# Moving the low half of the queries from GpSimd to VectorE, and the key copies ahead of the shifts, in an LSH attention kernel with two feed-forward stages

**Trace summary.** The page is one execution under the profiler, slowest core; times in us unless marked ns, Lnnn a source line. Parts: engine busy times, 40 slices in busy tenths (PEclk is TensorE's granted clock), DMA queues, the critical chain, the costliest instruction groups (busy, mean ns, idle before and its releaser), DMA issues.

```text
span 979.1 us, 16198 instructions
## 1 busy us (share of the span) xinstructions
PE 972.3 (99%) x5407; PEld 906.1 (93%) x5407; DVE 672.8 (69%) x1128; ACT 460.5 (47%) x851; POOL 430.8 (44%) x373
## 2 busy tenths in 40 slices
PE   8999999999999999999999999999999999999998
PEld 6999999999999999999989898998989889898997
DVE  8998898898946565475985656565565655656555
ACT  7888888897444343445543223223332232322321
POOL 5567779897474553744543313133131330413100
PEclk9999999999999999999999999999999999999999
DMA  6676766652001020010110101101002010010002
GB/s 155 167 180 178 183 167 168 179 154 69 22 22 65 1 64 22 22 45 20 39 49 22 44 22 44 43 21 43 21 22 64 21 43 21 21 65 21 22 21 109
DMA packets 50843, 65.12 MB, mean 67 GB/s; under 512 B 5360, under 2 KB 32672, under 8 KB 50800
## 3 DMA queue, kind: packets, MB, share of 16 engines
q1 hardware_dynamic: 50512, 64.29, 23.2%
q10 hardware_dynamic: 240, 0.20, 0.1%
q0 software_dynamic: 48, 0.10, 0.0%
HBM read 43.87 MB, written 3.19 MB: 48 GB/s over the span
## 4 chain that ended last, share of the span: by engine, by line
PE 97%; DVE 1%; DMA 1%; ACT 0%; issue 0%; ACTq 0%; SPq 0%; DVEq 0%
PE ps L1708 36%; PE ps L1731 27%; PE ps L1739 14%; PE ps L1657 7%; PE ps L1627 6%; PE ps L1638 6%; PE ps L1589 2%; DMA q_lo<-k_st 1%; DVE pT_lo L1180 0%; DVE prob L1173 0%; PE ps L1598 0%; PE ps L1834 0%; ACT L821 0%; DVE k_hi L1283 0%; ACTq L251 0%
## 5 line engine op out<-in xcount | busy, mean ns | idle before, releaser
L1708 PE MATMUL ps<-xq_hi,wu_hi 128*128 128x384 f32 x672 | 225.8, 336 | 0.0
L1708 PE MATMUL ps<-xq_lo,wu_hi 128*128 128x384 f32 x672 | 225.7, 336 | 0.0
L1708 PE MATMUL ps<-xq_hi,wu_lo 128*128 128x384 f32 x672 | 225.4, 335 | 0.0
L1392 DVE SCALAR_TENSOR_TENSOR acc<-ps,p_norm,acc 128x512 f32<-128x512 f32 x179 | 134.1, 749 | 98.6 <-PE ps L1731 98.1
L688 POOL TENSOR_TENSOR wu_lo<-wu_raw,wu_hi 128x768 fp32r<-128x768 f32 (+1 forms) x46 | 100.6, 2208 | 219.0 <-ACT wu_hi L894 219.0
L1731 PE MATMUL ps<-wd_hi,g_hi 128*128 128x512 f32 x382 | 150.1, 393 | 0.0
L1731 PE MATMUL ps<-wd_lo,g_hi 128*128 128x512 f32 x382 | 150.0, 393 | 0.0
L1731 PE MATMUL ps<-wd_hi,g_lo 128*128 128x512 f32 x382 | 149.0, 390 | 0.0
L1708 PEld LDWEIGHTS ps<-xq_hi,wu_lo 128*128 128x128 f32 x672 | 126.3, 188 | 4.3 <-DVE hb L1350 0.6
L1708 PEld LDWEIGHTS ps<-xq_lo,wu_hi 128*128 128x128 f32 x672 | 126.2, 188 | 4.2
L1708 PEld LDWEIGHTS ps<-xq_hi,wu_hi 128*128 128x128 f32 x672 | 126.3, 188 | 0.0
(11 more groups left out here) (135 smaller groups left out, 1743.4 us busy)
## 6 DMA issues: line engine op xcount, KB each, us to landing
wu_raw<-in_w SPq DMA_DIRECT2D x64, 128.0 KB, 2.6
wd_raw<-in_w SPq DMA_DIRECT2D x16, 512.0 KB, 3.4
q_raw<-in_qT SPq DMA_DIRECT2D x28, 192.0 KB, 3.5
k_raw<-in_kT SPq DMA_DIRECT2D x28, 192.0 KB, 3.4
wu_raw<-in_w_in SPq DMA_DIRECT2D x32, 128.0 KB, 2.4
wd_raw<-in_w_out SPq DMA_DIRECT2D x8, 512.0 KB, 3.6
v_raw<-in_vP SPq DMA_DIRECT2D x16, 192.0 KB, 2.8
inv_rows<-inv_dram SPq DMA_DIRECT2D x16, 192.0 KB, 3.2
```

Source lines behind the costliest of these rows:

```text
L1392: dve.scalar_tensor_tensor(out=part_of, in0=source, scalar=scale, in1=part_of, op0=ALU.mult, op1=ALU.add).then_inc(down_taken, 1)
L1708: mm = pe.matmul(to, w[:, wslot, k, :], x[:, xslot, k, :], start=start and k + m == 0, stop=k == 1 and m == 2, skip_group_check=not start)
```

**Starting point.**

- time, median of 3 runs (lowest to highest): 981.36 us (981.05 to 981.78)
- the profiled execution's own time: 980.96 us
- its span: 979.1 us
- PE, PEld busy: 972.3 us (99%), 906.1 us (93%)
- DVE, ACT, POOL busy: 672.8, 460.5, 430.8 us
- chain that ended last, by engine: PE 97%, DVE 1%, DMA 1%
- POOL L550 scaling in place, 128x768: 0.841 us each, 10 of them from 60 us on
- POOL L564 q_lo, 64x768: 1.843 us each, 11 of them from 60 us on
- POOL L578 k_st low half, 64x768: 1.846 us each
- DVE L1361, 384 wide: from PSUM; both operands in SBUF: 0.554 us; 0.839 us, mean

**Reference program.**

```python
# attention: 2 x 8 = 16 heads, 768 tokens, head_dim 64
q_bits = (einsum('bhsd,dk->bhsk', q, proj) > 0)          # 6 bits per token
k_bits = (einsum('bhsd,dk->bhsk', k, proj) > 0)
mask   = bucket(q_bits)[:, :, :, None] == bucket(k_bits)[:, :, None, :]
scores = (1 / sqrt(64)) * q @ k.T
scores = where(mask, scores, -1e9)
attn   = softmax(scores)                                 # divided by sum + 1e-9
x      = (attn @ v)            # transposed and reshaped to 1536 tokens x 512
h = x @ w_in;  g = h - tanh(h);  x = g @ w_out           # 512 -> 2048 -> 512
p = probs / (probs.sum(-1) + 1e-9)                       # 4 experts
out = sum over e of p[:, e] * (relu(x @ w1[e]) @ w2[e])  # 512 -> 1024 -> 512
```

**Patch.** For all heads from 2 on, GpSimd no longer scales the raw queries in place and no longer subtracts. It rounds `q_raw * QSCALE` straight into `q_hi`, and VectorE makes `q_lo = q_raw * QSCALE - q_hi` in one instruction in tile 4, behind the clamp of tile 5. GpSimd's rest of the keys does not wait for `q_lo` any more. In the first head VectorE's `rest_turned(h, 2)` moves ahead of the clamp. SP issues `spread_beside` before `shift_part`. Head 1 keeps the old way.

```diff
@@ sync: pair
+                        if exists(h + 2):
+                            spread_beside(h + 2, b)
                         if not at_zero(h):
                             shift_part(h - 1, 1 - b, it if b == 1 else it - 1)
-                        if exists(h + 2):
-                            spread_beside(h + 2, b)
@@ gpsimd
-                def q_scale(h):
-                    pool.wait_ge(q_loaded, 32 * h)
...
-                    raw = q_raw_of(h)
-                    pool.tensor_scalar(raw[:], raw[:], QSCALE, 1.0, ALU.mult, ALU.mult).then_inc(q_scaled, 1)
                 def q_round(h, b):
-                    pool.wait_ge(q_scaled, h)
+                    pool.wait_ge(q_loaded, 32 * h)
                     pool.wait_ge(score_full, QT * (h - 1))
-                    pool.tensor_scalar(q_hi[b][:], q_raw[:], 1.0, 1.0, ALU.mult,
+                    pool.tensor_scalar(q_hi[b][:], q_raw[:], QSCALE, 1.0, ALU.mult,
                                        ALU.mult).then_inc(q_hi_ready, 1)
-                def q_rest(h, b):
...
-                    pool.tensor_tensor(q_lo[b][0:D, :], q_raw_of(h)[0:D, :], q_hi[b][0:D, :].bitcast(F32),
-                                       ALU.subtract).then_inc(q_lo_ready, 1)
@@ gpsimd: k_rest
-                    pool.wait_ge(q_lo_ready, h + 1)
+                    if h == 1:
+                        pool.wait_ge(q_lo_ready, h + 1)
@@ gpsimd: pair
-                        if qt == 3 and not last:
-                            q_scale(h + 2)
                         if qt == 4 and not last:
                             q_round(h + 2, b)
                             k_round(h + 2, b)
                         if qt == 5 and not last:
-                            q_rest(h + 2, b)
                             k_rest(h + 2, b)
@@ vector
+                def q_rest(h, b):
+                    dve.wait_ge(q_hi_ready, h + 1)
+                    dve.scalar_tensor_tensor(out=q_lo[b][0:D, :], in0=q_raw[0:D, :], scalar=QSCALE,
+                                             in1=q_hi[b][0:D, :].bitcast(F32), op0=ALU.mult,
+                                             op1=ALU.subtract).then_inc(q_lo_ready, 1)
@@ vector: pair
+                        if first and qt == 3:
+                            rest_turned(h, 2)
                         if not (last and t == TILES - 1):
...
                             clamp(i + 1, ahead, ...)
+                        if qt == 4 and not last:
+                            q_rest(h + 2, b)
...
-                        elif not (first and qt == 0):
+                        elif not (first and qt in (0, 3)):
                             rest_turned(h - (qt == 0), (qt - 1) % QT)
```

More of the change, by code:

```diff
@@ L542, in _, with q_scale_first, q_rest_first @@
                                    channel_multiplier=1).then_inc(const_ready, 1)
-                def q_scale(h):
-                    pool.wait_ge(q_loaded, 32 * h)
-                    if isinstance(h, int) and h == 1:
-                        pool.wait_ge(q_hi_ready, h + 1)
-                    raw = q_raw_of(h)
+                def q_scale_first():
+                    pool.wait_ge(q_loaded, 32)
+                    pool.wait_ge(q_hi_ready, 2)
+                    raw = q_raw_of(1)
                     pool.tensor_scalar(raw[:], raw[:], QSCALE, 1.0, ALU.mult, ALU.mult).then_inc(q_scaled, 1)
                 def q_round(h, b):
-                    pool.wait_ge(q_scaled, h)
+                    pool.wait_ge(q_loaded, 32 * h)
                     pool.wait_ge(score_full, QT * (h - 1))
-                    pool.tensor_scalar(q_hi[b][:], q_raw[:], 1.0, 1.0, ALU.mult,
+                    pool.tensor_scalar(q_hi[b][:], q_raw[:], QSCALE, 1.0, ALU.mult,
                                        ALU.mult).then_inc(q_hi_ready, 1)
-                def q_rest(h, b):
[L559 to L563, removed]
-                    pool.tensor_tensor(q_lo[b][0:D, :], q_raw_of(h)[0:D, :], q_hi[b][0:D, :].bitcast(F32),
+                def q_rest_first():
+                    pool.wait_ge(q_lo_ready, 1)
+                    pool.wait_ge(q_scaled, 1)
+                    pool.wait_ge(q_hi_ready, 2)
+                    pool.wait_ge(k_hi_ready, 2)
+                    pool.tensor_tensor(q_lo[1][0:D, :], q_raw_of(1)[0:D, :], q_hi[1][0:D, :].bitcast(F32),
                                        ALU.subtract).then_inc(q_lo_ready, 1)
@@ L741, in _ @@
                 pool.wait_ge(const_ready, 3)
-                q_scale(1)
-                q_rest(1, 1)
+                q_scale_first()
+                q_rest_first()
                 k_rest(1, 1)
```

**Outcome.** New time over old: 1.0017, so close to no change.

| | before | after |
|---|---|---|
| median of 22 runs each (lowest to highest) | 981.21 us (980.16 to 983.30) | 982.92 us (981.68 to 984.27) |
| ratio of after to before, 95% interval | | 1.0017 (1.0010 to 1.0023) |
| span of the profiled execution | 979.1 us | 981.7 us |

What follows compares the result with a forecast made beforehand. TensorE was taken to bound the kernel where the change acts. Stalls of 0 to 1.4 us less a gain of 0.5 us came to about nothing: 981.5 us, range 980.0 to 985.5.

Steps and rivals of the forecast that it cites:

- stalls in each head: Attention heads: TensorE's transposes wait for low halves delayed by the new VectorE instruction, 0 to 0.1 us a head, 0 to 1.4 in all.
- a small gain: Attention: about 0.5 us in all, from the earlier key copy and a GpSimd no longer full.
- 14 equal stalls beside GpSimd: New VectorE instruction meets GpSimd's key rounding or keys' rest: 14 stalls of 0.3 us make 985.5 us; slower by over 0.2%: 0.31.
- TensorE bounds the kernel, so relieving GpSimd gives nothing by itself: Busiest attention stretch for GpSimd: TensorE worked 49.53 of 50 us, so taking work off GpSimd can return about 0.5 us.
- The new instruction fits barely in the 1.5 us of slack of an ordinary head, stalls of 0 to 0.1 us: VectorE, each head: about 0.95 us of new work against 1.5 us free of 13.6; stalls 0 to 0.1 us.
- the multiplication of one ordinary head by 14: Attention: stalls of 0 to 0.1 us a head, taken 14 times, give 0 to 1.4 us in all.
- The earlier key copy gives back 0.5 us: TensorE's one wait from 45 us on, 0.5 us for the key copy issued behind the shifts, is returned.
- VectorE and GpSimd hold each other up where both read SBUF: New instruction beside GpSimd's key rounding or keys' rest ends 0.3 us later or more; the strongest way to slower.

**Why the prediction was right in its time and partly wrong in its reasons.**

The forecast was 981.5 us, no change or a little slower, in a range of 980.0 to 985.5; measured were 982.92 us against 981.21. The main cause of the 1.7 us: TensorE stalls in two places. A head's length is here the distance from one bits product (TensorE's product that yields the bucket bits of the following head) to the next, 13.55 us in the ordinary case. In the first head VectorE has no slack, and the new subtraction makes it 11.63 instead of 10.85 us long; with that head put back as it was it took 10.82 us, and with all of it put back but the subtraction 11.60. And in one late head, VectorE waits for GpSimd's rounding of the queries, which stands behind a sum that the later shift had delayed; that head took 14.89 instead of 13.52 us, and 13.58 once another sum, for the next stage, was moved from in front of the rounding to two tiles later. With both places repaired the ratio to the kernel before was 0.9995 (0.9986 to 1.0004), against 1.0017 (1.0010 to 1.0023) for the change.

That the range held is in part luck. The forecast had about nothing, made of stalls in each head less a small gain; what happened was 2.2 us lost in two heads, 0.4 us in two others and 1.3 us gained in four. Of this it had only 0.5 us of the gain. Its upper half was meant for 14 equal stalls beside GpSimd, which did not come.

- "TensorE bounds the kernel, so relieving GpSimd gives nothing by itself": right. GpSimd lost 27.3 us of work and no ordinary head became shorter than 13.5 us.
- "The new instruction fits barely in the 1.5 us of slack of an ordinary head, stalls of 0 to 0.1 us": right, and at the low end. Heads 1 to 8 stayed at 13.53 to 13.57 us. VectorE's waiting for its two usual releasers between 45 and 215 us fell from 15.0 to 4.2 us, most of the 12.5 us of new work. A second such instruction, kept clear of GpSimd, made a head 0.93 us longer, so the slack was used up by the first; it stands against this that GpSimd got one more wait in that run, whose own cost was not measured.
- The step that failed by omission is the multiplication of one ordinary head by 14. The first head is not ordinary: with no head before it, it took 10.85 us, VectorE had no pause around its clamps, and the instruction cost 0.8 us there. Late heads are not either: GpSimd has sums for the next stage in them.
- "The earlier key copy gives back 0.5 us": it gave back more, and it was used up. Four heads of the kernel before were together 1.3 us over 13.55 us, only one of them with a recorded wait for the key copy (0.5 us); with the copies first, these four took 13.53 to 13.57 us, in the changed kernel and also with this order as the only change. But a copy moved ahead moves another back. With this order alone the time was 983.25 us, ratio 1.0024 (1.0014 to 1.0033), since GpSimd sums the shifted rows late and then hands over everything behind them late. The forecast counted the copy that goes first and not the one that goes second.
- The parts don't add: the order alone cost 0.24%, the move to VectorE alone 0.15% (0.06 to 0.24), both together 0.17%. The move takes 2.7 us a head off GpSimd, which would let it catch up after a late shift. One more run fits this reading without proving it: with the late sum moved and GpSimd still full, the next two heads took 14.61 and 14.19 us.
- "VectorE and GpSimd hold each other up where both read SBUF": the mechanism is there and was rare, as weighed. Of 14 new instructions 11 took 0.95 us and three 1.18, 1.20 and 1.57, in all 1.1 us more; the 1.57 is 0.62 us of the 1.37 by which the late head grew. It is the arrival that decides: in ordinary heads VectorE began its instruction just before GpSimd's next one, and GpSimd paid (2.43 for 1.85 us); where VectorE had to wait for the rounding of the queries, GpSimd's rounding of the keys began first and VectorE paid. The Trainium skill, page "SBUF — State Buffer", section "Who interferes with whom", says that a VectorE instruction with two SBUF inputs contends with a GpSimd one that reads SBUF, and calls this contention an exclusive lock. The trace agrees: a second subtraction that met GpSimd's took 2.47 us, and 0.95 us when kept apart from it.

Open: in the profiled execution of the changed kernel 0.8 us were also lost at the start of the next stage, where TensorE waited for a GpSimd low half after VectorE and GpSimd had met (a VectorE subtraction there took 2.90 us, 1.21 before). This wait shows in the profiles of four variants of the changed kernel and not in those of six others, nor in that of the kernel before, so I don't count it as shown to be the change's. The kernel with both places repaired has it and is still no slower than the kernel before. Open too is a wait of 1.5 us in the last head, with no releaser shown, in both kernels that had the key copies first and GpSimd still full.

**What to carry to other kernels.**

Slack measured in an ordinary turn of a loop holds for ordinary turns; check the first turn and those in which the next stage's work is mixed in, and keep the old form in those that have none. Before an engine that was never waited for gets a consumer that is on the critical path, look at everything that stands ahead of the result in its queue and move what isn't urgent behind it. When a transfer is put ahead of another, price the one that is now second by following who waits for it.

**What the runs showed of the hardware.**

Two equal VectorE instructions of 64x768 with both inputs in SBUF, back to back, took 946 and 2469 ns when GpSimd's subtraction of 1.85 us came up during the first, and 950 ns for the second when GpSimd's was made to wait. The engine that began first was not slowed: VectorE ahead by 0.23 us took 0.95 us and GpSimd 2.43 for 1.85; GpSimd's rounding ahead by 0.06 us took its usual 0.83 us and VectorE 1.57. The doubled subtraction cost 50.4 us on the whole kernel in the one case and 13.4 in the other.

In the kernel that lost those 50.4 us, TensorE was busy 43.33 of 50 us and its mean granted clock in that stretch was 0.93 of full speed, that is, in part of it the lower of its two levels, 1.2 GHz in place of 2.4. With the engines kept apart it was busy 47.22 of 50 us and the granted clock was 1.00. The stalls themselves, 32.0 us over 14 heads and 2.2 us in most, explain only part of the loss. TensorE's busy time for the same 5407 instructions was 990.1 us against 972.7 in the changed kernel, so some 17 us more went into products that ran slower. The heads show it: all but the first had the same stall of 2.2 us, yet four took 16.0 us and nine 17.6. After the stall that ended at 59.44 us, in a head of 16.0 us, the clock stayed at 1.00; after the one that ended at 75.43, in a head of 17.6 us, it fell for about 4 us (windows in the columns of the others):

```profile
60.00:62.00 2.00, 2.00 (x16) 1.96 (x15) 2.00 (x4) 1.11 (x3) 1.56 (x1) 1.00 0.83 232
76.00:78.00 2.00, 2.00 (x11) 1.91 (x10) 2.00 (x4) 1.12 (x3) 0.40 (x1) 0.53 0.71 197
78.00:80.00 2.00, 2.00 (x9) 1.95 (x9) 1.71 (x5) 1.81 (x5) 0.00 (x0) 0.62 0.85 254
80.00:82.00 2.00, 2.00 (x16) 1.93 (x15) 0.97 (x2) 1.43 (x3) 0.00 (x0) 1.00 0.16 42
```
